# The thresholds of two attention units move from ScalarE to VectorE

**Profiler page.** One profiled execution on the slowest core, in us unless ns is written; L12 is line 12 of the kernel. 1 busy time (PEld: TensorE's weight loads), 2 busy tenths in 40 slices (PEclk: granted clock), 3 DMA queues, 4 the chain that ended last, 5 costly groups with the idle time before them and its releaser, 6 DMA issues.

```text
span 831.9 us, 19267 instructions
## 1 busy us (share of the span) xinstructions
PE 811.6 (98%) x7864; PEld 744.7 (90%) x7864; DVE 441.3 (53%) x994; ACT 380.6 (46%) x846; POOL 384.9 (46%) x310
## 2 busy tenths in 40 slices
PE   7999999999999899999999999999999999999998
PEld 6777777777777789999999999999999999998987
DVE  5999999999998965332241322313223223366231
ACT  5888888888888853222121221212112112334232
POOL 5998775677773000073190550914607339047000
PEclk8999999999999999999999999999999999999999
DMA  5433233222331012100000000000000102222221
GB/s 148 107 106 93 73 104 106 73 71 71 87 104 49 2 47 82 51 1 29 2 1 29 1 30 1 1 29 2 30 1 1 55 7 74 83 83 84 93 79 64
DMA packets 28774, 44.76 MB, mean 54 GB/s; under 512 B 5456, under 2 KB 15504, under 8 KB 28688
## 3 DMA queue, kind: packets, MB, share of 16 engines
q1 hardware_dynamic: 25648, 38.61, 15.8%
q10 hardware_dynamic: 3040, 4.93, 1.6%
HBM read 34.09 MB, written 8.85 MB: 52 GB/s over the span
## 4 chain that ended last, share of the span: by engine, by line
PE 93%; ACT 2%; issue 2%; DVE 1%; SPq 1%; DMA 0%; ACTq 0%; DVEq 0%
PE psum L368 10%; PE psum L204 10%; PE psum L382 9%; PE psum L893 8%; PE psum L892 8%; PE psum L894 8%; PE psum L879 8%; PE psum L877 8%; PE psum L878 8%; PE psum L1181 2%; PE psum L1182 2%; PE psum L1183 2%; PE psum L1198 2%; PE psum L1199 2%; PE psum L1200 2%
## 5 line engine op out<-in xcount | busy, mean ns | idle before, releaser
L1025 DVE SCALAR_TENSOR_TENSOR h_lo<-psum,h_hi 128x288 fp32r<-128x288 f32 x128 | 58.6, 458 | 244.1 <-ACT h_hi L946 244.1
L946 ACT ACTIVATE h_hi<-psum 128x288 fp32r<-128x288 f32 x128 | 52.7, 412 | 255.6 <-PE psum L879 254.6
L879 PE MATMUL psum<-u_split,w_lo 128*128 128x288 f32 x508 | 150.4, 296 | 0.0
L877 PE MATMUL psum<-u_split,w_hi 128*128 128x288 f32 x508 | 150.2, 296 | 0.0
L878 PE MATMUL psum<-u_split,w_hi 128*128 128x288 f32 x508 | 150.0, 295 | 0.0
L1099 POOL TENSOR_TENSOR conv<-x_t,cw 128x576 f32<-128x576 f32 x14 | 16.1, 1151 | 274.2 <-DVE x_t L1033 273.6
L651 DVE SCALAR_TENSOR_TENSOR probs<-psum,thresh,exp_scores 128x576 f32<-128x576 f32 x160 | 126.6, 817 | 7.4 <-ACT exp_scores L495 4.5
L495 ACT ACTIVATE exp_scores<-psum,neg_max 128x576 f32<-128x576 f32 x160 | 119.2, 745 | 1.3 <-DVE neg_max L642 1.3
L642 DVE TENSOR_REDUCE neg_max<-psum 128x1 f32<-128x576 f32 x160 | 118.4, 746 | 0.4 <-PE psum L368 0.4
L368 PE MATMUL psum<-qk_split 64*128 64x288 f32 x640 | 104.6, 341 | 4.0 <-DVE probs L651 2.7
L524 ACT COPY probs_t<-psum 128x512 f32<-128x512 f32 (+3 forms) x156 | 99.8, 640 | 15.6 <-PE psum L382 15.0
(11 more groups left out here) (138 smaller groups left out, 1736.3 us busy)
## 6 DMA issues: line engine op xcount, KB each, us to landing
qk_raw<-in_qk SPq DMA_DIRECT2D x60, 216.0 KB, 3.7
out<-o_sb ACTq DMA_DIRECT2D x17, 256.0 KB, 2.0
v_main<-in_v SPq DMA_DIRECT2D x16, 256.0 KB, 2.8
w_stage<-in_w SPq DMA_DIRECT2D x16, 256.0 KB, 3.4
conv<-in_w SPq DMA_DIRECT2D x16, 256.0 KB, 2.6
conv_dram<-conv SPq DMA_DIRECT2D x7, 576.0 KB, 2.8
gates<-conv_dram SPq DMA_DIRECT2D x7, 576.0 KB, 3.6
w_val_stage<-in_w_val SPq DMA_DIRECT2D x4, 256.0 KB, 3.1
```

The costliest lines, as they stand in the source:

```text
L877: nc.tensor.matmul(out, w1_hi[:, cols], u_hi[:, half, d], start=(d == 0), stop=False)
L879: mm = nc.tensor.matmul(out, w1_lo[:, cols], u_hi[:, half, d], start=False, stop=(d == DB - 1))
```

**Starting point.**

| what | before |
|---|---|
| median of 3 runs (lowest, highest) | 834.66 us (832.35, 834.96) |
| the profiled execution's own time | 833.7 us |
| its span, mean granted TensorE clock | 831.9 us, 0.996 |
| PE busy | 811.6 us (98%) |
| DVE busy | 441.3 us (53%) |
| ACT busy | 380.6 us (46%) |
| POOL busy | 384.9 us (46%) |

**Reference program.**

```python
scores = scale * np.matmul(q, k.transpose(0, 1, 3, 2))
thresh = np.max(scores, axis=-1, keepdims=True) - tau
scores = np.where(scores >= thresh, scores, -1000000000.0)
scores = scores - np.max(scores, axis=-1, keepdims=True)
attn = np.exp(scores)
attn = attn / (np.sum(attn, axis=-1, keepdims=True) + 1e-09)
return np.matmul(attn, v).astype(np.float32)
...
```

**Change tried.** The offset (`tau`, or a huge number for a negative `tau`) is written once beside the six columns of negated maxima, into a tensor `bounds` of 128x6x2. The threshold of two units is then one negated sum over that pair on DVE, put behind the second maximum of the step and ahead of the normalisation. ACT's threshold instruction and its one wait for the offset are left out.

```diff
-    neg_huge = sb("neg_huge", [P, 1])
-    neg_offset = sb("neg_offset", [P, 1])
+    huge = sb("huge", [P, 1])
...
-    neg_max = sb("neg_max", [P, 6])
+    bounds = sb("bounds", [P, 6, 2])
+    neg_max, offsets = bounds[:, :, 0], bounds[:, :, 1]
...
-        def threshold(first, last):
-
-            cols = slice(col_of(first), col_of(last) + 1)
-            act.wait_ge(max_done, last + 1)
-            nc.scalar.activation(thresh[:, cols], neg_max[:, cols], ACT.Identity, scale=-1.0,
-                                 bias=neg_offset[:]).then_inc(thr_done, 1)
-
...
-        act.wait_ge(tau_ready, 3)
...
             exponent(2 * i)
             if i == 0:
                 first_queries_high(2)
-            threshold(2 * i, 2 * i + 1)
             if i > 0:
                 spread_inverse(i - 1)
             exponent(2 * i + 1)
...
         exponent(2 * STEPS - 2)
-        threshold(2 * STEPS - 2, 2 * STEPS - 1)
         token_high(0)
...
-        nc.vector.tensor_scalar(neg_huge[:], tau_sb[:], 0.0, -3.0e38, ALU.is_lt, ALU.mult).then_inc(tau_ready, 1)
+        nc.vector.tensor_scalar(huge[:], tau_sb[:], 0.0, 3.0e38, ALU.is_lt, ALU.mult).then_inc(tau_ready, 1)
         dve.wait_ge(tau_ready, 2)
-        nc.vector.tensor_scalar(neg_offset[:], tau_sb[:], -1.0, neg_huge[:], ALU.mult, ALU.min).then_inc(tau_ready, 1)
+        nc.vector.tensor_scalar(offsets, tau_sb[:].broadcast_to([P, 6]), 1.0, huge[:], ALU.mult, ALU.max
+                                ).then_inc(tau_ready, 1)
...
+        def threshold(first, last):
+
+            dve.wait_ge(max_done, last + 1)
+            if first == 0:
+                dve.wait_ge(tau_ready, 3)
+            nc.vector.tensor_reduce(thresh[:, col_of(first):col_of(last) + 1], bounds[:, col_of(first):col_of(last) + 1],
+                                    AX.X, ALU.add, negate=True).then_inc(thr_done, 1)
...
             maximum(2 * i + 1)
+            threshold(2 * i, 2 * i + 1)
             if i > 1:
                 normalise(dve, i - 2)
             weights(2 * i)
...
         maximum(2 * STEPS - 1)
+        threshold(2 * STEPS - 2, 2 * STEPS - 1)
         weights(2 * STEPS - 2)
```

**Estimate beforehand.** The prediction took DVE and TensorE to hold each other up in attention. Only 16 short steps gain, 0.13 us each, about 2 us: 834.66 less 2 is 832.6 us, range 829.5 to 836.

**After the run.** The edit saved 1.6% of the run time.

The kernel after takes 820.76 us (median of 4 runs, 820.26 to 821.18) against 834.69 us before in the same comparison: a ratio of 0.9839, interval 0.982 to 0.9858. That is 13.9 us less, seven times what was forecast. The profiled execution's span is 819.1 us (831.9 before), the granted clock 0.998 (0.996 before). The two profiled executions themselves (833.7 and 820.9 us) are 12.8 us apart; what follows is read from them.

The account below looks back on a forecast made before the run.

Parts of the forecast that it names:

- the threshold on ScalarE "costs nothing": Full attention steps: ScalarE's threshold, done at 152.60, is ahead of the weights at 152.78, so it costs no time.
- almost no gap: Attention stage: TensorE is nearly always busy, so DVE and TensorE hold each other up.
- 3.4 us of work for VectorE in a step: Attention step of two units: DVE spends about 3.4 us on maxima, weight products, reciprocal and normalisation.
- The ScalarE price: 64-query steps: weights wait for ScalarE's threshold; without it they start at about 156.02 instead of 156.15, 0.13 us earlier.
- 16 short steps: Every fifth attention step, 64 new queries, where the weights start just after ScalarE's threshold; each gains 0.13 us.
- The gain in one step of five: Only the 64-query steps gain: 0.13 us times 16, about 2 us in all.
- The VectorE sum: 80 sums added on DVE, 0.1 to 0.15 us each with the wait; hidden in 0.31 us idle in full steps.
- The slower case: Sum takes DVE 0.35 us; 64 full steps lose 0.04 us, 16 short ones 0.1 or more; about 839 us; slower: 0.16.

**Why the prediction was wrong.**

**The main cause.** A step is one block of queries for two heads; four steps of 128 new queries and one of 64 make a pair of heads. ScalarE's threshold stood in a ring that set the pace of the full steps, and taking it out shortened 64 of 80 steps by 0.17 to 0.22 us. That is 11.8 of the 12.8 us between the two profiled executions. The ring: ScalarE copies the first transposes out of PSUM, makes an exponent, (the threshold,) the inverse columns, a second exponent and the copy of the second transposes; only then may TensorE put the next first transposes there, which ScalarE's next copy waits for. From the start of one such copy to the next it took 3.57 us before and 3.39 us after; a pair of heads took 17.58 and 16.83 us. With an idle instruction of the same size put back on ScalarE in the old slot, the thresholds still on VectorE, the kernel took 832.12 us, beside 833.3 us of the kernel before; put just ahead of the second copy, with exponents and inverse columns as early as in the kernel after, 830.78 us; and just behind that copy 820.32 us, the time of the kernel after. ScalarE did not need to be full for that: between 60 and 260 us it was busy for 173 of the 200 us before. No run gave the first and the second transposes banks of their own, which would open the ring.

**The step that failed: that in a full step the threshold on ScalarE "costs nothing".** The prediction saw VectorE wait 0.31 us (0.30 in the profile) for TensorE's product with the values, took that as TensorE's own pace, and compared the threshold's end with the start of the weights, its one reader. It did not ask why TensorE was late. The product stands behind the first transposes in TensorE's order, and those were held by ScalarE's copy: their weight loads stood idle for 0.24 us, until 0.11 us behind its end. The line of the timeline said `issue`, and the prediction read TensorE as having "almost no gap", from matmul records that overlap (the last score matmuls start 0.13 us apart and last 0.29). The group of weight loads on the page before carried the hint, with 26.4 us idle:

```profile
L382 PEld LDWEIGHTS psum<-ident,probs 64*128 64x128 f32 x1269 | 59.4, 140 | 26.4 <-issue 22.6
```

On the page after:

```profile
L382 PEld LDWEIGHTS psum<-ident,probs 64*128 64x128 f32 x1269 | 59.1, 139 | 19.6 <-issue 12.3
```

An instruction on an engine with a fixed order can delay what stands behind it there; its own result's reader is only one of those who may wait. The prediction's 3.4 us of work for VectorE in a step was also too high: a full step of the kernel before took 3.57 us with 0.33 us idle, so 3.24, and VectorE was further from setting the pace than it said.

**The ScalarE price.** The forecast counted the threshold as a wait for its result, worth 0.13 us in 16 short steps. What it cost was its slot: the next instruction starts 0.19 us behind it, though it lasts 0.29 us, in all 64 full steps: 64 times 0.19 is 12.2 us, against 11.8 measured for the stage behind its first steps. The Trainium skill, "ScalarE: Activation LUTs", section "What ACT_TABLE_LOAD costs", says that an activation with a per-partition bias takes about 280 ns plus 0.833 ns an element and that back-to-back ones overlap by about 93 ns. For two elements that is an estimate of 0.282 us and 0.19 us from start to start; the record of 0.295 us is near the first and the distance of 0.19 us agrees with the second.

**The gain in one step of five: wrong in the net.** The forecast's 2 us were to come from the 16 steps that it calls short, where VectorE normalises 64 queries and the weights had started just after the threshold. (The 64 queries are those of two steps before; the step's own block has 128 new ones, and its threshold stood in the ring like the others.) That gate was real: the weights there start 3.23 us after those ahead instead of 3.37. But it is no gain by itself: with the idle instruction in the old slot and the thresholds on VectorE they were equally early and the pair of heads took 17.6 us as before; the steps around lost what this one had won. Where a step's own transposes are those of 64 queries, the time from copy to copy is 3.28 us before and after, and there the threshold cost nothing.

**The VectorE sum: hidden, as said, though larger.** The forecast put it at 0.1 to 0.15 us. It lasts 0.157 us and takes 0.18 us of VectorE's time: the sum starts 0.77 us after the second maximum where the next instruction used to start at 0.66, and what is behind it follows 0.07 us later. It fell into VectorE's idle time. With 77 of the 80 sums left out (old thresholds used) the kernel took 820.51 us (819.21 to 821.01), which is not told apart from the 820.76 (820.26 to 821.18) of the kernel after, and the pair of heads took 16.83 us in both. The slower case, a sum that outgrows the idle time, did not come about.

**The start.** The forecast said nothing of it. The first weights had waited 1.42 us before, the profile says for ScalarE's threshold, which stood behind a copy of queries there. They start at 9.56 us instead of 10.24, and at the first normalisation the kernel is 0.99 us ahead. With the idle instruction in the old slot they start at 9.55 and the third step's weights 0.86 us earlier than before, which is most of the 1.2 us that this kernel keeps. The granted clock has a stretch at its lower level (0.50, 1.2 GHz) from 12 to 18 us before; after, it is at full speed until 14 and its means are 0.53 and 0.61 in the two stretches of 2 us behind that. The mean clock changes from one execution to the next of the same kernel, and the span with it: of the ten with the idle instruction in the old slot, the one with a mean clock of 1.000 had a span of 829.4 us, the six at 0.998 830.0 to 830.5 and the three below 830.7 or 830.8. So part of the 0.99 us can be the clock's and not the change's; no run separates them.

**What to carry to other kernels.**

Before pricing an instruction by who reads its result, follow the engine's fixed order to the next thing that another engine waits for, often a copy that frees a buffer, and look whether a ring closes through it, even where no engine is full; add the starts along the ring and compare the sum with the period of the step. If they agree, every slot in it costs each round, and the same instruction one place behind the ring, where the engine waits anyway, can cost nothing. A gain at one step that is not in the ring can be given back around it, so judge by the whole period, here five steps.

**What was not expected of the hardware and its profile.**

- Idle time marked "issue" was a wait for another engine's copy. In full steps between 30 and 285 us the first transposes' weight load started 0.11 us after the end of the 768-wide copy, in all but at most two of the 58 or 59 steps of each trace: before, after, and with the idle instruction in each of its places; the profile labelled that gap `issue` in one kernel and `DVE probs` in another.
- On VectorE the sum, which waits for the result of the maximum directly ahead, starts 0.77 us after it; instructions that don't need that result start 0.65 to 0.67 us after it (reciprocal, normalisation; the maximum lasts 0.74 us). The 0.1 us is probably the price of that wait, but no run took the wait alone away. The Trainium skill, "VectorE: DVE Perf Modes", section "The DRAIN you can't avoid", reports from a chain of copies that the semaphore costs nothing extra; if the wait is the reason, the trace of this case differs.
